# A fused convolution and two feed-forward layers on one core: band matrix built on chip, weight loads on two queues, third convolution moved

### What does this kernel compute?

```python
w = softmax(weight, axis=-1)                 # 8 heads x 7 taps, sum + 1e-9
x_pad = 6 zero tokens ahead of each sequence
y[b,s,h,:] = sum_k w[h,k] * x_pad[b,s+k,h,:] # causal convolution, 24 features a head
h = y @ w_in1;  g = max(0.01*h, h);  z = g @ w_out1      # 192 -> 2048 -> 192
h = z @ w_in2
P = a0 + a1*h + a2*h^2 + a3*h^3
Q = 1 + |b0|*|h| + |b1|*h^2
out = (P / (Q + 1e-6)) @ w_out2
```

### What was edited?

The band matrix is no longer sent through DRAM. The taps are loaded twice, to seven partitions: once as before, once transposed (tap k of each head on partition k, as column 7). DVE makes the softmax on 7 partitions. A 7 x 112 matrix `modulo` holds the identity repeated 16 times. Seven small products with shifted pieces of it give the taps in all cyclic shifts (PSUM, 7 x 56); DVE copies them; two products, one per four heads, repeat them over 110 rows by 4 x 105 columns; DVE multiplies each with a 0/1 mask `inside` (110 x 104) that POOL makes. The 30 warming products become 7 ahead of this and 6 behind it.

The first two weight pieces are issued from ACT's queue; SP's queue waits until both have landed before it issues pieces 2 to 4, and loads the coefficients of layer 2 behind block 1's x. DVE works on those coefficients after `split_lo(2)`, ahead of its first step.

In step -1 layer 1's up products go first, then block 2 is convolved; ACT copies it (both halves) after the high part. The last two weight pieces are split in steps -2 and -1 instead of both in step -3. In steps 0 and 1 ACT does the first power ahead of the slope. The waits on split inputs move inside `up`, to the product that first reads each part.

```diff
-WARM_UP = 30
+WARM_UP = (7, 6)
-            share = (1, 2, 2, 2, 2, 2, 0, 2)
+            share = (1, 2, 2, 2, 2, 2, 0, 0, 1, 1)
 # SP
-            sp.dma_start(taps[:, :, :], weight.partition_broadcast(P)).then_inc(s_const, 16)
-            sp.dma_start(coef_a ...); sp.dma_start(coef_b ...)
+            sp.dma_start(taps[:, :, 0:K], weight.partition_broadcast(K)).then_inc(s_taps, 16)
+            sp.dma_start(taps[:, :, K:K + 1], weight.rearrange("h (k o) -> k h o", o=1)).then_inc(s_taps, 16)
             sp.wait_ge(s_zero, 1)
             load_x(0)
-            stage_weights(0)
-            stage_weights(1)
-            sp.wait_ge(s_row, 4)
-            for half, row in enumerate(tap_rows):
-                sp.dma_start(tap_dram[half * HEADS:(half + 1) * HEADS, :], row).then_inc(s_row_out, 16)
-            sp.wait_ge(s_row_out, 32)
-            sp.dma_start(band[:, :, :], bass.AP(tap_dram.tensor, 0, ...)).then_inc(s_band, 16)
+            sp.wait_ge(s_stage[0], staged(0))
+            sp.wait_ge(s_stage[1], staged(1))
             for k in range(2, 5):
...
             load_x(1)
+            sp.dma_start(coef_a ...); sp.dma_start(coef_b ...)
 # POOL: memsets of two 1 x 852 rows go; added are
+            nc.gpsimd.memset(modulo, 0.0)
+            nc.gpsimd.memset(inside, 1.0)
+            # after eye's select: one affine_select on modulo, two on inside
 # ACT
+            stage_weights(act, 0)
+            stage_weights(act, 1)
             act.wait_ge(s_tap, 2)
...
-                if n >= 0 and phase != CONV_AT:
+                if n >= 2 and phase != CONV_AT:
                     slope(n)
-                if runs(conv_block(n), BLOCKS):
+                if runs(conv_block(n), BLOCKS) and n != -1:
                     copy_conv(conv_block(n))
                 if n >= 0:
                     first_power(n)
-                    if phase == CONV_AT:
+                    if phase == CONV_AT or n < 2:
                         slope(n)
...
+                if n == -1:                       # after hi1
+                    copy_conv(conv_block(n))
 # DVE
+            V.tensor_tensor(stat[0], taps[:, :, K], stat[2], ALU.mult).then_inc(s_taps_ready, 1)
+            dve.wait_ge(s_cyc, 1)
+            V.tensor_copy(tap_cyc[:, :, :], cyc_ps).then_inc(s_cyc_sb, 1)
+            dve.wait_ge(s_inside, 3)
+            for half in range(2):
+                dve.wait_ge(s_band_ps, half + 1)
+                V.tensor_tensor(band[:, half * HEADS:(half + 1) * HEADS, :], band_ps(half)[:, :, 0:CT],
+                                inside.unsqueeze(1).to_broadcast([CROWS, HEADS, CT]), ALU.mult).then_inc(s_band, 1)
             split_lo(0)
+            copy_conv(0)
             split_lo(1)
-            copy_conv(0)
             split_xt(0)
             split_lo(2)
...
+            dve.wait_ge(s_const, 32)
+            V.scalar_tensor_tensor(coef_b ...)   # |b|, moved here
 # PE
+            warm(WARM_UP[0])
+            pe.wait_ge(s_modulo, 2)
+            pe.wait_ge(s_taps_ready, 1)
+            for j in range(K):
+                shift = (j + 1 - CT) % K
+                last = T.matmul(cyc_ps[:, j, :], modulo[:, shift:shift + K], tap_stat[:, 0, :], start=True, stop=True,
+                                skip_group_check=True)
+            last.then_inc(s_cyc, 1)
+            pe.wait_ge(s_cyc_sb, 1)
+            for half in range(2):
+                heads = tap_cyc[:, :, half * HEADS:(half + 1) * HEADS].rearrange("p j h -> p h j")
+                T.matmul(band_ps(half), modulo[:, 0:CROWS],
+                         heads.unsqueeze(2).to_broadcast([K, HEADS, CYCLED // K, K]), start=True,
+                         stop=True).then_inc(s_band_ps, 1)
+            warm(WARM_UP[1])
...
+            def xt_ready(c, j):
+                if c == 0 and j in (0, 3):
+                    pe.wait_ge(s_wlo, 1 if j == 0 else 2)
+                if j == 0 and c < 2:
+                    pe.wait_ge(s_xt_hi, 2 * c + 1)
+                if j == (2 if c < 2 else 0):
+                    pe.wait_ge(s_xt_lo, 2 * c + 1)
+                if j == 3:
+                    pe.wait_ge(s_xt_hi, 2 * c + 2)
+                    pe.wait_ge(s_xt_lo, 2 * c + 2)
+            def x2_ready(n, j):      # phase 0: x2_hi at j=0, first x2_lo at j=2, second at j=3
...
                     if n == 0:
-                        pe.wait_ge(s_wlo, 2 * PIECES)
+                        pe.wait_ge(s_wlo, PIECES + 4)
...
-                if convolves or transposes or leaves:
+                if n == -1:
+                    up_1()
+                    h1_free()
+                    convolve(conv_block(n))
+                elif convolves or transposes or leaves:
 # PE tail, step 120: both x2_lo waits ahead of the up products
```

More of the change, by code:

```diff
@@ L108, in conv_mlp_mlp @@
         one = sb("one", [P, 1])
[L109 to L113, removed]
+        CYC = -(-CROWS // K)
+        CYCLED = -(-CT // K) * K
+        inside = fold[0:CROWS, 0:CT]
+        modulo = fold[0:K, P:P + CYC * K]
         stage = [t[:, :] for t in (*pol, *den, *rec)]
@@ L302, in _ @@
-            sp.wait_ge(s_row_out, 32)
[L303 to L307, removed]
             for k in range(5, 2 * PIECES):
-                stage_weights(k)
+                stage_weights(sp, k)
             for c in range(2, BLOCKS + 3):
@@ L326, in _ @@
             nc.gpsimd.memset(eye[:, :], 0.0).then_inc(s_eye, 1)
-            for row in tap_rows:
-                nc.gpsimd.memset(row, 0.0).then_inc(s_row, 1)
+            nc.gpsimd.memset(modulo, 0.0).then_inc(s_modulo, 1)
+            nc.gpsimd.memset(inside, 1.0).then_inc(s_inside, 1)
             pool.wait_ge(s_eye, 1)
@@ L331, in _ @@
                                     pattern=[[1, P]], channel_multiplier=-1).then_inc(s_eye, 1)
+            pool.wait_ge(s_modulo, 1)
+            nc.gpsimd.affine_select(out=modulo, in_=modulo, compare_op=ALU.not_equal, fill=1.0, base=0,
+                                    pattern=[[0, CYC], [1, K]], channel_multiplier=-1).then_inc(s_modulo, 1)
+            pool.wait_ge(s_inside, 1)
+            nc.gpsimd.affine_select(out=inside, in_=inside, compare_op=ALU.is_ge, fill=0.0, base=1 - CT,
+                                    pattern=[[1, CT]], channel_multiplier=1).then_inc(s_inside, 1)
+            pool.wait_ge(s_inside, 2)
+            nc.gpsimd.affine_select(out=inside, in_=inside, compare_op=ALU.is_ge, fill=0.0, base=CROWS - 1,
+                                    pattern=[[-1, CT]], channel_multiplier=-1).then_inc(s_inside, 1)
             def denominator(n):
@@ L672, in convolve @@
                 for h in range(H):
+                    if c == 0 and h % HEADS == 0:
+                        pe.wait_ge(s_band, h // HEADS + 1)
                     last = T.matmul(conv_ps(c, h // HEADS)[:, h % HEADS], band[:, h, :],
@@ L702, in transpose_out, with up @@
                 last.then_inc(s_ot, 1)
-            def up(m, pair0, dst, rest_ready, done):
+            def xt_ready(c, j):
[9 more added lines that the diff above has]
+            def x2_ready(n, j):
+                c = n // STEPS
+                if n % STEPS == 0 and j == 0:
+                    pe.wait_ge(s_x2_hi, c + 1)
+                if n % STEPS == 0 and j == 2:
+                    pe.wait_ge(s_x2_lo, 2 * c + 1)
+                if n % STEPS == 0 and j == 3:
+                    pe.wait_ge(s_x2_lo, 2 * c + 2)
+            def up(m, pair0, dst, ready, done):
                 for half in range(2):
@@ L710, in up @@
                     for j, (lhs, part) in enumerate(terms):
-                        if half == 0 and j == 3:
-                            rest_ready()
+                        if half == 0:
+                            ready(j)
                         last = T.matmul(dst[:, half, :], lhs, xs[m][:, part, :], start=(j == 0), stop=(j == 4))
@@ L759, in step @@
                         pe.wait_ge(s_lo1, LEAD)
[L761 to L768, removed]
+                    up(1, n, hidden_2(n), lambda j: x2_ready(n, j), s_h2)
+                if convolves and n != -1:
                     if conv_block(n) > 1:
@@ L889, in _, with warm @@
             pe.wait_ge(s_eye, 2)
-            for _ in range(WARM_UP):
-                T.matmul(h2[:, 0, 0:P], eye[:, :], eye[:, :], start=True, stop=True)
+            def warm(count):
+                for _ in range(count):
+                    T.matmul(h2[:, 0, 0:P], eye[:, :], eye[:, :], start=True, stop=True)
+            warm(WARM_UP[0])
[13 more added lines that the diff above has]
+            warm(WARM_UP[1])
             every_step(step, tail)
```

112 lines of the change are left out of this document (55 added, 57 removed).

### What did one profiled run look like?

The page is one execution under the profiler, slowest core; times in us unless marked ns, Lnnn a source line. Parts: engine busy times, 40 slices in busy tenths (PEclk is TensorE's granted clock), DMA queues, the critical chain, the costliest instruction groups (busy, mean ns, idle before and its releaser), DMA issues.

```text
span 1300.7 us, 14911 instructions
## 1 busy us (share of the span) xinstructions
PE 1254.8 (96%) x5788; PEld 1034.8 (80%) x5788; DVE 1039.7 (80%) x901; ACT 1042.9 (80%) x1025; POOL 611.3 (47%) x264
## 2 busy tenths in 40 slices
PE   6979999999999999999999999999999999999866
PEld 5768888888888888888888888888888888878744
DVE  2648878888788888888888788878878788887886
ACT  3768888888888888888888888888888888888874
POOL 0014454545545455454454544545545445454563
PEclk8999999999999999999999999999999999999898
DMA  6300000000000000000000000000000000000000
GB/s 184 94 14 1 1 26 2 26 1 1 26 1 26 1 19 7 2 26 1 26 1 1 26 1 26 1 27 1 1 26 1 26 1 13 1 1 14 0 13 12
DMA packets 25092, 21.73 MB, mean 17 GB/s; under 512 B 2909, under 2 KB 23997, under 8 KB 25023
## 3 DMA queue, kind: packets, MB, share of 16 engines
q1 hardware_dynamic: 25023, 20.80, 5.5%
HBM read 14.49 MB, written 6.30 MB: 16 GB/s over the span
## 4 chain that ended last, share of the span: by engine, by line
PE 90%; POOL 3%; issue 3%; DVE 2%; ACT 2%; DMA 1%; POOLq 0%; SPq 0%; ACTq 0%; DVEq 0%
PE h L713 43%; PE acc L723 8%; PE acc L732 8%; PE acc L733 8%; PE acc L725 8%; PE acc L724 8%; PE h L673 2%; POOL lo L342 1%; POOL den L337 1%; PE h L700 1%; POOL pol L337 1%; PE h L699 1%; PE h L687 0%; PE h L688 0%; ACT hi L451 0%
## 5 line engine op out<-in xcount | busy, mean ns | idle before, releaser
L713 PE MATMUL h<-xs,wa 128*128 128x512 f32 x2530 | 608.8, 392 | 16.4 <-DVE den L587 4.8
L337 POOL TENSOR_TENSOR den<-den,rec 128x1024 f32<-128x1024 f32 x125 | 300.9, 2407 | 665.7 <-DVE den L587 415.5
L713 PEld LDWEIGHTS h<-xs,wa 128*128 128x128 f32 x2530 | 475.6, 189 | 124.5 <-issue 9.2
L342 POOL TENSOR_TENSOR lo<-den,rec 128x1024 fp32r<-128x1024 f32 x124 | 299.4, 2414 | 6.7 <-DVE den L587 6.7
L575 DVE SCALAR_TENSOR_TENSOR hi<-pol,coef_a,rec 128x1024 fp32r<-128x1024 f32 x118 | 151.6, 1285 | 109.8 <-issue 68.8
L732 PE MATMUL acc<-lo,wb 128*128 128x512 f32 x512 | 201.1, 393 | 8.5 <-POOL lo L342 8.5
L723 PE MATMUL acc<-hi,wb 128*128 128x512 f32 x512 | 204.7, 400 | 2.7 <-ACT out_cm L464 1.4
L390 ACT ACTIVATE rec<-h 128x1024 f32<-128x1024 f32 x125 | 128.4, 1027 | 97.4 <-PE h L713 90.6
L725 PE MATMUL acc<-hi,wb 128*128 128x512 f32 x512 | 200.8, 392 | 0.0
L724 PE MATMUL acc<-hi,wb 128*128 128x512 f32 x512 | 200.7, 392 | 0.0
L733 PE MATMUL acc<-lo,wb 128*128 128x512 f32 x512 | 200.4, 391 | 0.0
(11 more groups left out here) (105 smaller groups left out, 959.4 us busy)
## 6 DMA issues: line engine op xcount, KB each, us to landing
out<-out_tok SPq DMA_DIRECT2D x16, 384.0 KB, 2.8
x_tok<-in_x SPq DMA_DIRECT2D x64, 82.5 KB
rec<-in_moe_w_out SPq DMA_DIRECT2D x4, 384.0 KB, 4.4
x_tok<-in_x SPq DMA_DIRECT2D x16, 78.0 KB
pol<-in_moe_w_out SPq DMA_DIRECT2D x3, 384.0 KB, 4.0
pol<-in_moe_w_in SPq DMA_DIRECT2D x2, 512.0 KB, 6.2
den<-in_moe_w_in SPq DMA_DIRECT2D x2, 512.0 KB, 4.7
rec<-in_moe_w_in SPq DMA_DIRECT2D x4, 256.0 KB, 5.4
```

The lines of the kernel that those rows point to most:

```text
L337: nc.gpsimd.tensor_tensor(den_of(n)[:, :], den_of(n)[:, :], rec[n % RECS][:, :], ALU.mult).then_inc(s_den, 1)
L342: nc.gpsimd.tensor_tensor(lo2[n % 2][:, :], den_of(n)[:, :], rec[n % RECS][:, :], ALU.mult).then_inc(s_lo2, 1)
L713: last = T.matmul(dst[:, half, :], lhs, xs[m][:, part, :], start=(j == 0), stop=(j == 4))
```

### How long did it take before?

| | us |
|---|---|
| median of 3 runs | 1303.29 (1302.88 to 1303.89) |
| the profiled execution | 1303.33 |
| its span, first to last instruction | 1300.7 |
| mean granted clock of TensorE | 0.987 of full |
| PE busy | 1254.8 |
| ACT / DVE / POOL busy | 1042.9 / 1039.7 / 611.3 |

### What was expected?

PE was busy 1254.8 of 1300.7 us, so only the first 106 us could gain: 5.7 (start) + 5.7 (fill) - 0.8 (steady state) = 10.6 off 1303.29, giving 1292.7; own range 1290.5 to 1295, 8 in 10 1289.8 to 1298.2.

### Did it help?

The kernel now needs 0.75% less time.

The changed kernel takes 1293.53 us (median of 4 runs, 1292.81 to 1294.62) where the one before takes 1303.29: 0.9925 of it, 95% interval 0.9908 to 0.9943, 9.8 us less. Forecast were 1292.7 and 10.6 less.

The account below looks back on a forecast made before the run.

Parts of the forecast that it names:

- (a): Start of the kernel: first hidden pair ready earlier than 27.44 us, by 5.7 us.
- rival C: Start: taps land late, at 8.0 us, with weights under way; 2.9 us lost, total 1295.6; chance 0.12.
- Small products: Start, after the softmax: seven products, 14 records, 0.1 us each and 0.3 for the way out, done at 8.45.
- the convolution at the high clock: Start, block 0: convolution takes 1.80 us at 2.4 GHz, PE having been busy since 8.7; done at 15.8.
- rival B: Start: clock stays at 1.2 GHz until the up products; gain 6.1 us, total 1297.2; chance 0.20.
- the 24 that was named as the sign of being wrong: Start: a first hidden pair later than 24 us would show the prediction wrong.
- (b): Fill from the first hidden pair to step 2: shorter by 5.7 us.
- Rival D: Fill, steps -2 and -1: ACT or DVE has no room, half of (b) given back; total 1295.5; chance 0.09.
- Steps 0 to 2: Power-before-slope order: step 2 starts 17.3 us after step 0 as before; 0, bounds -0.5 and +0.6.
- Steady state: Later blocks: second wait on the fourth product of 14 blocks loses 0 to 1.5 us, 0.8 taken.
- Tail: End of kernel, step 120: waits for both parts, the later already landed; 0.
- Rival E: Tail meets the low clock: 13 us lost, total 1306, slower than before; chance 0.04.

Follow-up runs that it names:

- e4: Changed kernel with ACT's two weight pieces issued only after the taps have landed; 1292.30 us.
- e7: Changed kernel with the two band products made over 128 rows instead of 7, the extra rows zero; 1290.50 us.
- e11: Changed kernel with exponential before ACT's weight loads, slope before first power, band products over 128 rows, no six warming products behind them; 1289.58 us.
- e12: Changed kernel with the fill undone: block 2 convolved and copied ahead of step -1's products, last two weight pieces split in step -3; 1299.95 us.
- e5: Kernel before with only the fill: block 2's convolution and copies later in step -1, last weight pieces split in steps -2 and -1; 1296.72 us.
- e1: Changed kernel with ACT doing the slope ahead of the first power again in steps 0 and 1; 1292.44 us.
- e6: Kernel before with only the waits on split inputs moved inside the up products; 1300.75 us.

### Why was the prediction right, and where it was not?

The time lies 0.8 us from the forecast, well inside the range. The mechanism was right in both parts; four terms were off and offset each other, so that the sum came this close is in part luck.

**(a) The start: 5.7 forecast, 4.8 measured.** Taps: 5.1 taken, 5.76 measured; the reason given (weights beside it) was right, and was rival C in small. Rival C's "with the queues empty" was a wrong reading: in the kernel before a 28 KB load of taps was ahead of that 3.3 us load, and without it and without weights e4's took 2.0. Small products: 1.7 taken for them and their way out, but fourteen took 0.49 in all, (0.49 - 0.16) / 13 = 25 ns start to start. The Trainium skill ("TensorE: Matmul & The Clock Gate", Wait — 56ns, not 53.3ns?) gives two issue floors, 25 ns and, with hardware decode off, 62 ns. The measurement has the lower one, and not the 62 ns that I weighed. The two errors cancel: band products began at 8.26 for a forecast 8.7. Band and warming products took 3.2 and 2.9, forecast 3.05 and 2.55 (the first by luck: I scaled the columns by the clock, and they take 3.2 at either level, see below), the convolution began at 14.12 for 14.0. The step that failed is the next: "PE has by then been busy without a real gap since 8.7, over 5 us", so the convolution at the high clock. It took 2.46 for 1.80, since the clock came back at 15.4. The busy stretch was there; e7 and e11 show that band products over 7 rows are not the same as warming products for it. Transposes and up products then were at the high clock, as forecast: between the forecast and rival B, much nearer the forecast. That this execution lies so near is luck too. In e12, whose start is the same, the clock was low under nearly the whole convolution (3.19 us) and the first pair came at 25.06, near rival B's 25.5 and beyond the 24 that was named as the sign of being wrong; the three executions of this start gained 4.8, 4.3 and 2.4 us.

**(b) The fill: 5.7 forecast, 5.4 measured, 5.6 alone (e5).** Step by step as worked out: step -2 gains 1.8, step -1 waits 0.33 for `split_x2` (0.5 forecast), no wait on `conv_sb`. Rival D is out.

**Steps 0 to 2: 0 forecast, -1.3 measured** (0.28 - 1.58). The wait moved from step 1 (0.33 us) to step 2 (2.64), and DVE began the numerator of step 1 14.45 us after step 0, without idle, as the prediction put it (14.7). The distance of step 2 fell from 17.3 to 17.0. What was missed is what one long wait does that two short ones don't: the clock fell, which cost 1.6 us, outside the bounds of -0.5 and +0.6 given for that edit. I had counted the edit's price in waits alone. e1 shows it: with the same waits in sum (3.1 for 3.0) but in two pieces the clock stayed up.

**Steady state: -0.8 forecast, +1.0 measured.** The wrong sign, "they only issue". I counted the second wait that the fourth product got (it costs nothing that shows) and missed that the first product of a block's layer 2 starts 0.09 us sooner, of which 0.03 is lost again at the second. e6 shows that the finer waits make it, not why: both kernels have two waits ahead of that product, on other semaphores and in another order, and no run here takes them apart.

**Tail: 0 forecast, -0.2.** Rival E did not show. The last 90 us before the end, in the kernel before and in the changed one (columns as in the earlier trace rows): granted clock 0.87 and 0.86.

```profile
1210.00:1300.00 90.00, 65.64 (x247) 49.45 (x245) 70.99 (x59) 58.24 (x55) 47.48 (x20) 0.87 0.03 9
```

```profile
1200.00:1290.00 90.00, 65.94 (x248) 49.68 (x246) 71.05 (x59) 58.25 (x55) 47.46 (x20) 0.86 0.03 9
```

### What carries over to other kernels?

Price an edit that shifts waits by the longest idle stretch it leaves on TensorE, not only by the sum: here 2.6 us in one piece cost 1.6 us more in the products behind it than 1.6 and 1.5 in two, in five executions of seven. Before a small load that starts everything, keep large transfers off the DMA engines, whichever queue they come from, and put ACT's table load ahead of its DMA issues. And when parts are as independent as these, run each alone: the total was right here by errors of both signs.

### What did the runs show of the hardware?

- Records of the small products (7 x 7 weights, 8 columns) start 25 ns apart; each lasts 164 ns.
- The two band products, four records of 420 columns, took 3.2 to 3.3 us in every run: 3.21 in the changed kernel, nearly all of it at the low clock, and 3.21 in e11, all of it at the high one (its stretch 5.92 to 9.10 above). Their records start 0.75 us apart, 1.8 ns a column, where the warming products took 0.11 us for 128 columns at the high level (0.86 ns). The level of the clock didn't bound them. Their moving operand repeats seven numbers at a stride of eight, 15 times over; whether that is it was not tried.
- The second load of the taps landed 2.0 us after issue with only the tiles of x beside it, and 4.5 (changed) to 5.0 (e7, e12) with one megabyte of weights issued from another engine's queue around the same time. The Trainium skill ("DMA: Bandwidth & Descriptors", Rules for kernel authors) says that all issuing engines share the same DMA engines. The trace agrees. The same section warns that a strided last dimension costs one descriptor per element; with 56 elements no cost shows.
- ACT's DMA issues delay its own table load: at 0.81 us when an activation stands first, at 2.42 behind three issues, at 4.85 behind three issues that waited.
- The clock column prints 1.00 up to the first change that the profile records; the durations of the products (421 ns for 275) tell the level there.
